# Expert tiles: h transposed by transfers and VectorE squares instead of TensorE, weights issued by ScalarE, y in two banks

## The diff under test

TensorE no longer transposes h. The sync engine moves h from one place in on-chip memory to another in four transfers per tile, so that squares of 32 lie where VectorE's transpose (which works within squares of 32 by 32) can finish the job, into the same PSUM banks as before; w2 is stored in the order of rows that this gives. The weights after the first loads are issued by ScalarE inside `refill`, after VectorE has subtracted the half that lay in the raw buffer. y alternates between two PSUM banks. The order in which ScalarE and VectorE do relu, refills and the parts of h is new: each does the parts of the next tile's h in the turn of this tile. The software queue's scratch is set to 8192.

```diff
+            def h_by_quarter(t):                      # sync engine
+                sp.wait_ge(s_relu, 2 * t + 2)
+                if t:
+                    sp.wait_ge(s_th, 2 * t)
...
+                for b in range(QT):
+                    sp.dma_start(h_q[b * QL:(b + 1) * QL, :].rearrange("i (a f) -> i a f", a=QT),
+                                 h_sb[:, b * FE // QT:(b + 1) * FE // QT]).then_inc(s_hq, 16)
+            h_by_quarter(0)
+            h_by_quarter(1)
             sp.wait_ge(s_tabs, 1)
             load_weights(1, 0)
+            h_by_quarter(2)
+            h_by_quarter(3)
             sp.wait_ge(s_gs, 1)
             load_weights(1, 1)
             load_weights(2, 0)
+            h_by_quarter(4)
             load_weights(2, 1)
-            load_weights(3, 0)
-            for r in range(4, E):
-                load_weights(r, 0)
-                load_weights(r - 1, 1)
-            load_weights(E - 1, 1)
+            for t in range(TA + 1, NT):
+                h_by_quarter(t)
...
             def relu(t, n):                           # ScalarE
...
-                    act.wait_ge(s_th, 2 * t)
+                    act.wait_ge(s_hq, 16 * QT * t)
...
                     split_high(visit + 2, bass.ds(par, 1), which)
+                    load_next(visit + 2, which, act.value_load(expert_i[0:1, at1(visit + 3)], min_val=0, max_val=E - 1))
+            def load_next(r, which, e):
...
+                for p in range(2):
+                    act.wait_ge(split, 2 * r + p + 1)
+                    act.dma_start(raw_w[:, cols], src[bass.ds(e, 1), :, cols].rearrange("o p n -> (o p) n")
+                                  ).then_inc(loaded[p], 16)
+            def tile(j, ahead=2):
+                before, after = steer(j - 1), steer(j + 1)
+                relu(j + 1, 0)
+                relu(j + 1, 1)
                 if ahead >= 2:
                     tile_x_high(j + 2)
+                refill(j - 1, 1, before)
+                h_high(j + 1)
+                refill(j + 1, 0, after)
...
+            def h_transposed(t):                      # VectorE
+                dve.wait_ge(s_hq, 16 * QT * t + 16 * QT)
+                for n in range(2):
+                    if not (isinstance(t, int) and t == 0):
+                        dve.wait_ge(s_tlo, 2 * t + n - 1)
+                    squares = h_q.rearrange("p (a k l) -> p a k l", a=QT, l=QL)[:, :, 4 * n:4 * n + 4, :]
+                    dve.transpose(ps_th[n].rearrange("p (k i a) -> p a k i", a=QT, i=QL), squares).then_inc(s_th, 1)
...
             def tile(j, q, sc, ahead=2):
+                before, after = steer(j - 1), steer(j + 1)
                 if ahead >= 2:
                     tile_x_low(j + 2)
+                refill(j - 1, 1, before)
+                h_transposed(j + 1)
+                h_low(j + 1)
                 scale_y(j, q, sc)
+                refill(j + 1, 0, after)
...
             def tile(j, q, arrived, ahead=2):         # TensorE
                 if ahead >= 1:
                     nvisit, npar = steer(j + 1)
                     mm1(j + 1, 0, nvisit, npar)
-                h_transpose(j, ahead == 0)
-                if ahead >= 1:
                     mm1(j + 1, 1, nvisit, npar)
                 if ahead >= 2:
                     x_transpose(j + 2, q, arrived)
                 visit, par = steer(j)
-                mm2(j, visit, par)
+                mm2(j, visit, par, ps_y2[q] if ahead else ps_yl)
```

More of the change, by code:

```diff
@@ L56 @@
 SHIFT = P.bit_length() - 1
+QT = 4
+QL = P // QT
 T_DECAY = 0
@@ L128, in build @@
         th = [XS[:, 1, a, 0:FE] for a in range(2)]
+        GSf = GS[:].bitcast(F32).rearrange("p b a t -> p (b a t)")
+        h_q = GSf[:, 0:FE]
+        y_last = sb("y_last", [P, D], F32)[:]
         ARENA = 47 * 256
@@ L167, in build @@
         stage = [arena[:, at:at + HALF // 2] for at in (R_W1, R_IDX - HALF // 2)]
-        y_last = h_sb[:, 0:D]
         used[0] = R_IDX
@@ L179, in build @@
         refill_i = part(TJ).bitcast(I32)
-        expert_i = part(E).bitcast(I32)
+        expert_i = part(E + 1).bitcast(I32)
         ntile_i = part(2).bitcast(I32)
@@ L245, in build @@
         ps_th = [ps[:, 1, :], ps[:, 2, :]]
-        ps_tx, ps_y2 = ps[:, 0, :], ps[:, 5, :]
+        ps_tx = ps[:, 0, :]
+        ps_y2, ps_yl = [ps[:, 5, :], ps[:, 6, :]], ps[:, 7, :]
         ps_rank0, ps_inv0 = ps[:, 2, 0:(EC + 1) * E], ps[:, 1, 0:5 * TA]
@@ L290, in build @@
         s_m2, s_y = sem("mm2_done"), sem("y_scaled")
+        s_hq = sem("h_by_quarter")
         def at1(j):
@@ L456, in _ @@
                 sp.wait_ge(s_room[s], 16 * (NBLK + 1))
+            def h_by_quarter(t):
+                sp.wait_ge(s_relu, 2 * t + 2)
+                if t:
+                    sp.wait_ge(s_th, 2 * t)
+                if t >= NT0:
+                    sp.wait_ge(s_hq, 16 * QT * t)
+                for b in range(QT):
[3 more added lines that the diff above has]
+            h_by_quarter(1)
             sp.wait_ge(s_tabs, 1)
             load_weights(1, 0)
+            h_by_quarter(2)
+            h_by_quarter(3)
             sp.wait_ge(s_gs, 1)
@@ L461, in _ @@
             load_weights(2, 0)
+            h_by_quarter(4)
             load_weights(2, 1)
-            load_weights(3, 0)
-            for r in range(4, E):
-                load_weights(r, 0)
-                load_weights(r - 1, 1)
-            load_weights(E - 1, 1)
+            for t in range(TA + 1, NT):
+                h_by_quarter(t)
+            sp.wait_ge(s_hq, 16 * QT * NT)
         @block.gpsimd
@@ L517, in scatter @@
             def scatter(t, q):
-                pool.wait_ge(s_y, t + 1)
+                pool.wait_ge(s_y, t + 2)
                 pool.sem_inc(s_turn, 1)
@@ L573, in _ @@
             pool.wait_ge(s_jc, final + 1)
-            pool.wait_ge(s_y, final + 1)
+            pool.wait_ge(s_y, final + 2)
             pool.sem_inc(s_turn, 1)
@@ L737, in refill @@
                 with act.If(flag > 0):
-                    visit = act.value_load(visit_i[0:1, at1(j)], min_val=0, max_val=E - 1)
+                    visit = act.value_load(visit_i[0:1, at1(j)], min_val=0, max_val=E - 3)
                     par = act.value_load(parity_i[0:1, at1(j)], min_val=0, max_val=1)
@@ L744, in refill @@
                     split_high(visit + 2, bass.ds(par, 1), which)
[L746 to L751, removed]
-                if ahead >= 1:
-                    relu(j + 1, 0)
-                    relu(j + 1, 1)
+                    load_next(visit + 2, which, act.value_load(expert_i[0:1, at1(visit + 3)], min_val=0, max_val=E - 1))
+            def load_next(r, which, e):
+                raw_w, loaded, split, src = ((raw1, s_r1, s_w1, w1), (raw2, s_r2, s_w2, w2))[which]
+                for p in range(2):
+                    cols = slice(p * HALF // 2, (p + 1) * HALF // 2)
+                    act.wait_ge(split, 2 * r + p + 1)
[5 more added lines that the diff above has]
+                relu(j + 1, 1)
                 if ahead >= 2:
                     tile_x_high(j + 2)
-                if refills and ahead >= 1:
-                    refill(j + 1, 0, after)
+                refill(j - 1, 1, before)
+                h_high(j + 1)
+                refill(j + 1, 0, after)
             for j in range(1, TA):
-                tile(j, refills=False)
+                h_high(j)
+                relu(j + 1, 0)
+                relu(j + 1, 1)
+                tile_x_high(j + 2)
                 if j >= TA - 2:
@@ L765, in _ @@
             refill(TA, 0, steer(TA))
+            h_high(TA)
             with act.Fori(TA, NT0 - 1) as j:
@@ L768, in _ @@
             n_tiles = act.value_load(ntile_i[0:1, 0:1], min_val=NT0, max_val=NT)
-            final = act.value_load(ntile_i[0:1, 1:2], min_val=NT0 - 1, max_val=NT - 1)
             def ending(j):
@@ L778, in _ @@
             ending(NT0)
-            h_high(final)
+            act.sem_inc(s_relu, 2 * (NT - NT0))
+            for p in range(2):
+                act.wait_ge(s_r1[p], 16 * E)
+                act.wait_ge(s_r2[p], 16 * E)
         @block.vector
@@ L784, in _ @@
             dve.sem_inc(s_lgc, 1)
+            dve.sem_inc(s_y, 1)
             dve.wait_ge(s_dec, 16)
@@ L902, in route_constants @@
                 go(dve.memset(refill_i[:, 0:TA], 0))
+                go(dve.memset(expert_i[:, E:E + 1], 0))
                 done(dve.tensor_scalar(lim, iota[:, 0:NCH], float(P), None, ALU.mult))
@@ L971, in first_expert @@
                 done(dve.reduce_sum(number, by(pairs, E), AXX))
-                dve.tensor_copy(expert_i, number).then_inc(s_visits, 1)
+                dve.tensor_copy(expert_i[:, 0:E], number).then_inc(s_visits, 1)
             def early_slots():
@@ L1090, in scale_y @@
                     dve.wait_ge(s_sc[q], sc)
-                dve.tensor_scalar(y_sb[q], ps_y2, gate_s[:, at1(t)], None, ALU.mult).then_inc(s_y, 1)
+                dve.tensor_scalar(y_sb[q], ps_y2[q], gate_s[:, at1(t)], None, ALU.mult).then_inc(s_y, 1)
```

(42 more changed lines are left out.)

## The program it belongs to

```python
expert_idx = np.argmax(x @ w_gate, axis=1)       # x: 3072 x 512, 8 experts
gate_w = softmax(x @ w_gate)[token, expert_idx]
for e in range(8):
    mask = expert_idx == e
    xe = x[mask]
    h = np.maximum(xe @ w1[e], 0.0)              # w1[e]: 512 x 1024
    out[mask] = gate_w[mask, None] * (h @ w2[e]) # w2[e]: 1024 x 512
```

## The kernel as it stood

| | |
|---|---|
| time, median of 3 runs | 1010.57 us (1010.51 to 1011.48) |
| profiled execution: its time, its span | 1011.04 us, 1009.3 us |
| busy share of the span | TensorE 98%, VectorE 49%, ScalarE 43%, GpSimd 14% |
| granted TensorE clock, mean | 0.995 of full |
| TensorE busy, 630 to 700 us | 70.0 of 70 us |
| TensorE busy, 700 to 830 us | 129.4 of 130 us |
| TensorE busy, 830 to 1000 us | 166.3 of 170 us |
| `h_transpose` on TensorE (L1456) | 232 squares, 30.4 us busy |
| relu (L704), mean of one half | 0.60 us |
| scaling of y (L1091), mean | 0.75 us |

### Its profile

How to read it: one execution, slowest core, us unless ns; L and a number is a source line. 1 busy time by engine, 2 the same in 40 slices (tenths; PEclk the granted TensorE clock), 3 DMA queues, 4 the chain that set the end, 5 groups by cost and what they waited for, 6 DMA issues and landing times.

```text
span 1009.3 us, 17631 instructions
## 1 busy us (share of the span) xinstructions
PE 984.3 (98%) x5968; PEld 852.7 (84%) x5969; DVE 495.3 (49%) x1003; ACT 435.1 (43%) x756; POOL 136.5 (14%) x171
## 2 busy tenths in 40 slices
PE   6999999999999999999999999999999999999995
PEld 5888888888888888898888988888888888888884
DVE  3653455455455456456366597554223424345553
ACT  2764444444543544534544546333223323335442
POOL 3012101001001001001000002021111211211210
PEclk9999999999999999999999999999999999999998
DMA  8523211112112012012021014146111212452830
GB/s 330 188 104 127 73 32 54 52 35 73 39 40 79 28 47 84 23 52 83 4 71 44 32 43 146 53 175 243 43 42 47 111 42 68 182 200 65 339 125 21
DMA packets 28774, 91.83 MB, mean 91 GB/s; under 512 B 4062, under 2 KB 4190, under 8 KB 23584
## 3 DMA queue, kind: packets, MB, share of 16 engines
q1 hardware_dynamic: 23904, 76.48, 21.4%
q0 software_dynamic: 4800, 14.42, 4.4%
HBM read 78.30 MB, written 13.89 MB: 91 GB/s over the span
## 4 chain that ended last, share of the span: by engine, by line
PE 90%; DVE 4%; ACT 2%; issue 2%; DMA 1%; DVEq 0%; POOL 0%; SPq 0%; ACTq 0%; POOLq 0%
PE ps L1357 25%; PE ps L1340 25%; PE ps L1446 16%; PE ps L1471 13%; PE ps L1253 3%; PE ps L1456 3%; PE ps L1261 2%; PE ps L1430 1%; PE ps L1278 1%; ACT W L692 1%; PE ps L1270 1%; DVE arena L859 1%; DMA arena<-x_rows,arena 1%; DMA arena<-table 1%; DVE W L1074 0%
## 5 line engine op out<-in xcount | busy, mean ns | idle before, releaser
L1357 PE MATMUL ps<-W,GS 128*128 128x512 f32 x1152 | 280.0, 396 | 1.8 <-DVE GS L848 1.8
L1340 PE MATMUL ps<-XS,W 128*128 128x384 f32 x1536 | 278.9, 336 | 2.1 <-DVE XS L811 1.6
L1340 PEld LDWEIGHTS ps<-XS,W 128*128 128x128 f32 x1536 | 269.4, 188 | 8.0 <-DVE XS L811 1.8
L1357 PEld LDWEIGHTS ps<-W,GS 128*128 128x128 f32 x1152 | 212.3, 188 | 51.0 <-issue 3.1
L1446 PE MATMUL ps<-W,XS 128*128 (+1 forms) x696 | 172.4, 397 | 2.4 <-DVE XS L1078 2.4
L844 DVE SCALAR_TENSOR_TENSOR arena<-ps,arena 128x384 f32<-128x384 f32 x128 | 71.1, 556 | 204.3 <-ACT arena L642 204.2
L1471 PE MATMUL ps<-W,XS 128*128 (+1 forms) x696 | 165.7, 393 | 1.2 <-DVE XS L1084 1.2
L638 ACT ACTIVATE arena<-ps 128x384 f32<-128x384 f32 x128 | 62.8, 490 | 221.7 <-PE ps L1340 189.0
L1446 PEld LDWEIGHTS ps<-W,XS 128*128 128x128 f32 x696 | 129.3, 190 | 29.7 <-issue 4.5
L1471 PEld LDWEIGHTS ps<-W,XS 128*128 128x128 f32 x696 | 128.5, 188 | 27.0 <-issue 1.4
L859 DVE CUSTOM_DVE_ANT_0 arena<-arena 128x512 bf16<-128x512 f32 x168 | 118.3, 743 | 0.0
(11 more groups left out here) (167 smaller groups left out, 591.9 us busy)
## 6 DMA issues: line engine op xcount, KB each, us to landing
arena<-w SPq DMA_DIRECT2D x32, 1024.0 KB, 6.3
arena<-kT SPq DMA_DIRECT2D x24, 256.0 KB, 2.9
arena<-qT SPq DMA_DIRECT2D x24, 256.0 KB, 3.3
arena<-v SPq DMA_DIRECT2D x24, 256.0 KB, 4.3
arena<-k SPq DMA_DIRECT2D x24, 256.0 KB, 4.4
x_rows<-arena SPq DMA_DIRECT2D x24, 256.0 KB, 4.9
arena<-w_out SPq DMA_DIRECT2D x4, 1024.0 KB, 5.0
arena<-w_in SPq DMA_DIRECT2D x3, 1024.0 KB, 5.0
```

Of the source, the lines that this page charges most:

```text
L1340: last = pe.matmul(ps_h[g % 2], w_in_s[a][:, g // 4, k_, (g % 4) * P:(g % 4 + 1) * P], xs[half][b][:, k_, :], start=(k_ == 0 and a + b == ...
L1357: last = pe.matmul(ps_x[s], GS[:, g % 2, a, s * P:(s + 1) * P], w_out_s[b][:, g, :], start=(g == 0 and a + b == 0), stop=(g == GF - 1 and ...
```

## On the chip

Run time went up by 4.4%.

The changed kernel takes 1054.1 us (median of 4 runs, 1052.22 to 1058.36) against 1010.54 before: ratio 1.0436, 95% interval 1.0402 to 1.0471. It is slower by 43.6 us, where 14 us less were forecast. The profiled execution has a span of 1050.1 us, 40.8 more than before.

The account below looks back on a forecast made before the run. The prediction took TensorE to bound the tile stage. Its sum: 1010.6 - 25 (transposes) - 1 (end) + 8 (refills) + 4 (first tiles) = 996.6; it predicted 996.5 us, between 987 and 1007, faster 0.86.

Parts of the forecast that it names:

- The gain on ordinary tiles: Tile stage: without the eight TensorE transposes of h, ordinary tiles run without a wait, at 11.37 us instead of 12.24.
- the forecast's strongest way to a slower time: VectorE's fp32 transposes into PSUM: say 3.5 us each, most tiles wait 1.5 us, about 1030 us; slower had chance 0.10.
- The 25 us that it counted for all 29 tiles: Tile stage: 29 tiles times 0.87 us of transposes taken off TensorE, nearly the most the change can give.
- The room for h's new way: Between a tile's two products: relu, transfer, transposes, copy and first subtraction take about 8.5 us, against 11.4 us available.
- The refills, the failing step: Where an expert's last tile is done: 1 to 2 us of stall at some six places, 8 us in all.
- The first tiles: Start of tile stage: another 4 us lost, to VectorE's routing and the third h transfer behind a weight load.
- The end: End of the program: about 1 us of waits there to be gained, subtracted in the sum.
- all but about 4 us of the last 379: Tile stage: TensorE taken as busy for all of the last 379 us except about 4, so it bounds the stage.

## Afterwards

### Why the prediction was wrong

**The main cause of the slower time is ScalarE's issuing of the expert weights.** A refill splits a new expert's weights (w1 or w2) when the last tile of the old one is done. In it ScalarE now waits until VectorE has subtracted both halves, issues two loads, and only then goes on. In the trace its split of w1 ends at 786.65 us and relu starts at 791.85: 5.2 us lost, 2.9 of them until VectorE is done, where the kernel before lost none. This happens at six of the 12 refills, those of w1 (5.2 us at four, 4.6 at two); at those of w2 ScalarE's next work waits for VectorE in any case. With this part alone put into the kernel before, the time went from 1009.7 to 1040.2 us. With it taken out of the changed kernel (whose transfers of h for four tiles that are not there, at the end, were left out), the time went from 1037.0 to 1008.5. One caution: that kernel also leaves out the last load, which nobody reads. What it costs depends on the work around it: 30.5 us in the old order, 28.6 in the new one, and 12.8 in the new one when h is not moved (1004.5 against 991.7). Not moved means that VectorE transposes h where relu left it; its columns then lie in another order than w2 has, and the other work keeps its size. Which share of it is the wait for VectorE, and which the issue and the register reads, no run separates.

The other two parts are the transfers for the four missing tiles at the end (17.1 us, 1054.1 against 1037.0) and h's way, which costs 16.8 us even when the sync engine loads (1008.5 against 991.7). No run changed the order of work or the two banks of y alone.

**The gain on ordinary tiles: right.** The forecast was that a tile without the eight TensorE transposes takes 11.37 us instead of 12.24, and that the transposes on VectorE cost 0.7 us each. The tile takes 11.35 to 11.37 us, the seven tiles without a refill 79.7 us instead of 85.7, and the transpose of 128 x 512 fp32 into PSUM 0.704 us. The Trainium skill ("Vector Engine (DVE) Microarchitecture Reference", section 3.8) says that the 32 x 32 transpose keeps up one element per cycle per lane; the trace agrees in so far as it took about as long as the subtraction of the same size, 0.685 us. So the forecast's strongest way to a slower time, a transpose of 3.5 us, did not happen; the kernel got slower another way. The 25 us that it counted for all 29 tiles came out in no run: with the sync engine loading and h not moved the span was 18.4 us shorter than before, 4.3 of them at the end of the program.

**The room for h's new way: 3 us forecast, about 1 there.** The forecast compared a latency (8.5 us for relu, transfer, transposes, copy and first subtraction) with the 11.4 us between a tile's two products, and found 3 us of room. But ScalarE takes its work in a fixed order, and in it the copies of tile 10's h come before relu of tile 11, which comes before the transfer of tile 11. So h's way is a ring that has to turn once per tile: two relus 1.1, three issues 1.9, the fourth transfer from its issue to landing 3.6 to 4.1, first transpose 0.8, two copies 1.2, and 1.3 until relu starts, about 9.9 to 10.4 us under TensorE's 11.35. Where it ran without a wait, relu followed relu in 10.5 and 10.1 us (814.85, 825.36, 835.44). So ordinary tiles did run without a wait, as forecast, but with a third of the room, and what is put into the ring at a refill beyond that comes out as a stall. This fits what was measured: ScalarE's loads cost 12.8 us when h is not moved and 28.6 when it is.

**The refills, the failing step: 8 us forecast, about 45 measured.** The forecast did say that ScalarE waits for VectorE in a refill, but put 1 to 2 us of stall on it at each of six changes of expert, a figure without a sum behind it. At a refill of w1 the ring of about 10 us takes in 8.9 more for the split, the wait and the issue, against a tile of 11.35. From the fourth tile to the last the changed kernel takes 328.9 us, and 25 tiles of 11.37 would be 284.3. The first three changes of expert cost 6.7, 6.8 and 7.4 us each. At the first of them TensorE stood from 790.7 to 794.5, and the product behind ran 8.44 us instead of 5.44. The profile's granted clock is 0.65 from 794 to 803 us and 1.00 from 720 to 765: TensorE had been at 2.4 GHz, stood for 3.8 us, and then worked at 1.2 GHz for part of the product. The Trainium skill ("TensorE: Matmul & The Clock Gate", "What's actually happening") has the array's clock at half rate after idle time; the fall behind the stall agrees. Over the stage the same products were busy for 349.1 us against 338.1 before, as more of them ran at the lower clock; the forecast had no term for these 11 us. With the sync engine loading, tiles 11 to 22 took 137.5 us against 136.4 at 11.37 each, so there the forecast's idea of nearly no stall would have held.

**The short experts at the end** (tiles 23 to 28) are where refills follow each other on neighbouring tiles. They took 91.4 us against 70.8 before. At 977.6 us the chain of waits of the changed kernel stands for 6.7 us on a load of weights itself. With the sync engine loading they took 83.3, and with h not moved either 75.5. Of what was left in that last kernel, 5.0 us fell on one tile, whose gathered rows of x took 11.3 us to land while the sync engine loaded weights.

**The first tiles: 4 us forecast, 9.4 measured.** They ended 5.9 us later than before, where four times 0.87 less was to be had. The reasons given were VectorE's routing work and a transfer of h behind a weight load, and the second was right in kind: the third transfer of h was issued behind two weight loads of 1 MB, at 668.1 us although relu had ended at 664.2, and its data came at about 678.8. Without the transfers of h the same tiles ended at 691.0 (loads by the sync engine) and 692.1 (by ScalarE), against 699.6.

**The end: 1 us less forecast, 12.1 more measured.** The forecast's "all but about 4 us of the last 379" leaves out the 9.5 us behind the last product. And it did not read the sync engine's loop, which was in the diff: it runs for the 33 tiles that are possible and moves h four times for tiles that are not there, each waiting for the one before. With only the 29 transfers the kernel took 1037.0 us instead of 1054.1. With these four turns left out, 4.3 us show that were not forecast either: behind the last product the program took 5.2 us instead of 9.5, as GpSimd's drain at the end went from 4.97 to 0.64 us. It did so in every kernel here whose software queue has its scratch set to 8192. No run changed that alone, so the cause is argued, not shown.

By stage, on the profiled spans: +5.9 (tiles 0 to 3), -5.9 (4 to 10), +8.1 (11 to 22), +20.7 (23 to 28), +12.1 (behind the last) make the 40.8 us, but for rounding.

### What to carry to other kernels

An engine that computes should not issue a transfer which must wait for another engine: the wait and the issue stand in its order ahead of everything else, here 5.2 us at a refill of w1 and 13 to 31 us in all, by what stood around them. When work moves off the busy engine, don't only compare its latency with the distance between two products; follow each helper engine's order once around, add up the ring, and compare that with the time per tile, with the irregular work in it. And read loops that are written for the largest case to their end, as their empty turns can be what ends the program.

### What the runs showed of the hardware

- A transfer of 128 KB from one place in on-chip memory to another, in rows of 1 KB, took 0.55 to 0.65 us to issue and 3.6 us from issue to landing; four in a row took 5.8 us from the first issue to the last landing (952.10 to 957.90). A weight load of 1 MB took 0.34 us to issue. So the issuing was 2.5 of these 5.8 us.
- A transfer on one engine's queue took longer beside loads on another's: with 1 MB loads issued by ScalarE around it, h's last quarter took 9.5 us instead of about 4. The Trainium skill ("DMA: Bandwidth & Descriptors", "Issuing engines are not separate DMA queues") says that DMAs started by different engines run on the same 16 DMA engines and interleave; the trace agrees.
- Register work and branches on ScalarE take time: relu started 1.28 us behind the copies of h, and 2.05 us with one more flag read and two more branches per tile. Behind a split of 3.7 us that no wait followed, the same work did not show: relu started as the split ended.
